# Second dense matmul with x2's columns on the partitions, and its rows turned for memory

## The diff under test

The second dense matmul swaps its operands: the weights are stationary and the activations move, so that x2 comes out with its columns on the partitions, as the gate's matmul takes it. The gate's sixteen small matmuls run at once, without transposes ahead of them. The rows that go to memory are now made by transposes and copied by VectorE, four steps beside the next chunk; those of the last chunk are made at the start of the expert stage. Buffers `attn_t`, `w_raw` and `act_f` become parts of one area, which later holds the gathered rows. Cut to its core:

```diff
             def store(c):
                 for k in range(4):
-                    sp.wait_ge(x2_out, 4 * c + k + 1)
+                    sp.wait_ge(turned_copied, 4 * c + k + 1)
...
-                    sp.dma_start(x2_dram[rows, :], x2[:, k, :]).then_inc(x2_stored, 16)
+                    sp.dma_start(x2_dram[rows, :], x2_rows[:, k, :]).then_inc(x2_stored, 16)
...
-            store(2)
...
             def outputs(c, again):
-                act.wait_ge(x2_summed, NF * c + NF)
...
                 for k in range(4):
+                    if k < 3:
+                        act.wait_ge(x2_block, 3 * c + k + 1)
+                    else:
+                        act.wait_ge(x2_summed, NF * c + NF)
                     act.activation(x2[:, k, :], x2_ps[k][:], ACT.Copy).then_inc(x2_out, 1)
...
                 if f < 4:
                     dve.wait_ge(x2_turned, 4 * c + f + 2)
-                    dve.tensor_copy(x2_t[:, :, P * f:P * f + P], turn_ps[:]).then_inc(turned_copied, 1)
+                    if f == 0:
+                        dve.wait_ge(x2_stored, 64 * c + 16)
+                    dve.tensor_copy(x2_rows[:, f, :], turn_ps[:]).then_inc(turned_copied, 1)
...
                     for x, z in ((act_hi, 0), (act_hi, 1), (act_lo, 0)):
-                        op = pe.matmul(x2_ps[k][:], x[f % 3][:, rows], weights(f, z)[:, 1, :],
+                        op = pe.matmul(x2_ps[k][:], weights(f, z)[:, 1, cols], x[f % 3],
...
+            def gate_logits(c):
...
+                for k in range(4):
                     for a in range(KD):
+                        if k == 0:
+                            pe.wait_ge(x2_out, 4 * c + a + 1)
+                        op = pe.matmul(logit_ps[:, E * k:E * k + E], x2[:, a, P * k:P * k + P], gate[:, a, :],
...
+            def rows_step(c, k):
+
+                if later(4 * c + k, 1):
+                    pe.wait_ge(turned_copied, 4 * c + k)
+                for a in range(KD):
+                    op = pe.transpose(turn_ps[:, a, :], x2[:, a, P * k:P * k + P], identity[:])
+                op.then_inc(x2_turned, 1)
...
-                    if later(c, 1) and f < 5:
-                        gate_step(c - 1, f)
+                    if later(c, 1) and f == 0:
+                        gate_logits(c - 1)
+                    if later(c, 1) and f < 4:
+                        rows_step(c - 1, f)
...
-            for f in range(5):
-                gate_step(NC - 1, f)
+            gate_logits(NC - 1)
```

In `experts`, where GpSimd's wait for the stored rows also moves behind its fetch of the fourth ring slot:

```diff
         def _(sp):
...
+            for k in range(4):
+                sp.wait_ge(x2_rowed, k + 1)
+                at = 1 + N - 512 + P * k
+                sp.dma_start(x2_dram[at:at + P, :], x2_rows[:, k, :]).then_inc(x2_stored, 16)
...
         def _(act):
+            for k in range(4):
+                act.wait_ge(x2_turned, k + 1)
+                act.activation(x2_rows[:, k, :].rearrange("p (a c) -> p a c", a=KD), rows_turned_ps[k][:],
+                               ACT.Copy).then_inc(x2_rowed, 1)
             act.wait_ge(r, 6)
...
         def _(pe):
+            for k in range(4):
+                for a in range(KD):
+                    op = pe.transpose(rows_turned_ps[k][:, a, :], x2[:, a, P * k:P * k + P], identity[:])
+                op.then_inc(x2_turned, 1)
             pe.wait_ge(r, 5)
```

More of the change, by code:

```diff
@@ L706, in dense_mlp @@
 def dense_mlp(nc, consts, tables, made, ring, w2, w_split, w_loaded, x2_stored, stage, w_parts, staged, w_in_out, xT,
-              s, b, w_gate, x2_dram, logits):
+              act_f, s, b, w_gate, x2_dram, logits):
     identity, ones = consts
@@ L734, in dense_mlp @@
         x_lo = sbuf("x_lo", [P, KD, 512], F32R)
-        act_f = sbuf("act_f", [P, 3, 512])
         act_hi = [spare[1][:, x, :] for x in range(2)] + [sbuf("act_hi2", [P, 512], F32R)[:]]
@@ L740, in dense_mlp @@
         w2_hi = spare[0]
-        x2_t = stage[:].rearrange("p a (b c) -> p (a b) c", b=2)
+        x2_rows = stage[:].rearrange("p a (b c) -> p (a b) c", b=2)
         scale = sbuf("scale_bias", [P, 2])
@@ L749, in dense_mlp @@
         (consts_in, w_hi_done, w_lo_done, x_hi_done, x_lo_done, h_ready, squared, act_done, act_hi_done,
-         act_lo_done, x2_summed, x2_out, x2_turned, turned_copied,
+         act_lo_done, x2_summed, x2_block, x2_out, x2_turned, turned_copied,
          logits_ready, logits_done, relued, w2_hi_done, w2_lo_done) = [sem(x) for x in (
              "consts_in", "w_hi_done", "w_lo_done", "x_hi_done", "x_lo_done", "h_ready", "squared",
-             "act_done", "act_hi_done", "act_lo_done", "x2_summed", "x2_out", "x2_turned",
+             "act_done", "act_hi_done", "act_lo_done", "x2_summed", "x2_block", "x2_out", "x2_turned",
              "turned_copied", "logits_ready2", "logits_done", "relued", "w2_hi_done", "w2_lo_done")]
@@ L851, in outputs @@
             def outputs(c, again):
-                act.wait_ge(x2_summed, NF * c + NF)
                 act.wait_ge(x_lo_done, KD)
                 if again:
-                    act.wait_ge(x2_stored, 64 * c + 16)
                     act.wait_ge(x2_turned, 4 * c + 1)
                 for k in range(4):
+                    if k < 3:
+                        act.wait_ge(x2_block, 3 * c + k + 1)
+                    else:
+                        act.wait_ge(x2_summed, NF * c + NF)
                     act.activation(x2[:, k, :], x2_ps[k][:], ACT.Copy).then_inc(x2_out, 1)
@@ L907, in gate_step @@
                     dve.wait_ge(x2_turned, 4 * c + f + 2)
-                    dve.tensor_copy(x2_t[:, :, P * f:P * f + P], turn_ps[:]).then_inc(turned_copied, 1)
-                if f == 5:
+                    if f == 0:
+                        dve.wait_ge(x2_stored, 64 * c + 16)
+                    dve.tensor_copy(x2_rows[:, f, :], turn_ps[:]).then_inc(turned_copied, 1)
+                if f == 4:
                     dve.wait_ge(logits_ready, c + 1)
@@ L933, in chunk @@
                         weights_lo(f + AHEAD)
-                    if later(c, 1) and 1 <= f <= 6:
+                    if later(c, 1) and 1 <= f <= 5:
                         gate_step(c - 1, f - 1)
@@ L938, in _ @@
             all_chunks(dve, chunk)
-            for f in range(6):
-                gate_step(NC - 1, f)
+            gate_step(NC - 1, 4)
         @block.tensor
@@ L965, in down @@
                         pe.wait_ge(x2_out, 4 * c)
-                    rows = slice(P * k, P * k + P)
+                    cols = slice(P * k, P * k + P)
                     for x, z in ((act_hi, 0), (act_hi, 1), (act_lo, 0)):
-                        op = pe.matmul(x2_ps[k][:], x[f % 3][:, rows], weights(f, z)[:, 1, :],
+                        op = pe.matmul(x2_ps[k][:], weights(f, z)[:, 1, cols], x[f % 3],
                                        start=f == 0 and (x, z) == (act_hi, 0), stop=f == NF - 1 and x is act_lo)
+                    if f == NF - 1 and k < 3:
+                        op.then_inc(x2_block, 1)
@@ L970, in down @@
                 op.then_inc(x2_summed, 1)
[L972 to L977, removed]
+            def gate_logits(c):
+                pe.wait_ge(consts_in, 48)
+                if later(c, 1):
                     pe.wait_ge(logits_done, c)
-                if f < 4:
+                for k in range(4):
@@ L980, in gate_step @@
                     for a in range(KD):
[L981 to L988, removed]
-                                       start=a == 0, stop=a == KD - 1)
-                    if k == 3:
-                        op.then_inc(logits_ready, 1)
+                        if k == 0:
+                            pe.wait_ge(x2_out, 4 * c + a + 1)
@@ new lines, in gate_logits @@
+                        op = pe.matmul(logit_ps[:, E * k:E * k + E], x2[:, a, P * k:P * k + P], gate[:, a, :],
+                                       start=a == 0, stop=a == KD - 1)
+                op.then_inc(logits_ready, 1)
+            def rows_step(c, k):
[4 more added lines that the diff above has]
+                op.then_inc(x2_turned, 1)
@@ L1031, in routing_constants, with experts @@
                        pattern=[[1, P]], channel_multiplier=-1).then_inc(made, 1)
-def experts(nc, consts, tables, ring, w_split, w_loaded, x2_stored, logits, x2_dram, out):
+def experts(nc, consts, tables, ring, w_split, w_loaded, x2_stored, logits, xg, xT, x2_dram, out):
     identity, ones = consts
@@ L1049, in sem @@
             return ctx.enter_context(nc.semaphore(name))
-        xg = sbuf("xg", [P, (T_MAX + 2) * DM])
+        x2 = xT[:, :, 0:512]
+        x2_rows = xT[:, :, 1024:1536]
         l_max = sbuf("l_max", [P, T_ALL])
@@ L1094, in experts @@
         y_ps = [psum(f"y_ps{x}", [P, DM]) for x in range(2)]
+        rows_turned_ps = [turn_ps, ht_ps[0], ht_ps[1], y_ps[1][:].rearrange("p (a c) -> p a c", a=KD)]
         rank_ps = h_ps[0][:, 0:T_ALL * E].rearrange("p (t e) -> p t e", t=T_ALL)
@@ L1098, in experts @@
         table_ps = y_ps[1][:, 0:3 * T_PAD].rearrange("p (k t) -> p k t", k=3)
```

(21 more changed lines are left out.)

## The computation

```python
x = attention(q, k, v, centroids)             # 1536 x 512
h = x @ moe_w_in                              # 512 -> 2048
r = np.maximum(h, 0.0)
x2 = (s * (r * r) + b) @ moe_w_out            # 2048 -> 512
logits = x2 @ w_gate                          # 512 -> 8
expert_idx = np.argmax(logits, axis=1)
gate_w = softmax(logits)[tokens, expert_idx]
for e in range(8):
    mask = expert_idx == e
    ye = np.maximum(x2[mask] @ w1[e], 0.0) @ w2[e]
    out[mask] = gate_w[mask, None] * ye
```

## Where the time went without the edit

| | before |
|---|---|
| median of 3 runs | 879.82 us (879.43 to 882.74) |
| profiled execution, its own time | 879.97 us |
| its span | 878.2 us |
| TensorE busy (matmul / weight load) | 798.1 us (91%) / 608.5 us (69%) |
| VectorE / ScalarE / GpSimd busy | 430.9 / 370.8 / 331.8 us |
| chain that ended last | PE 20%, DMA 4% (ring<-w_split) of the span |
| last matmul of x2 begins its last 12 | 619.81 us |
| first copy of the last chunk's x2 from PSUM | 622.73 us |
| last copy of logits (DVE L913) | 633.09 us |
| first instruction of the expert stage | 633.56 us |
| four transposes in the last chunk | 0.63 to 1.09 us |
| x2 rows to memory, last chunk | four issues, 8.5 us to landing (median) |

### Profiler output for the unedited kernel

How to read it: one execution, slowest core, us unless ns; L and a number is a source line. 1 busy time by engine, 2 the same in 40 slices (tenths; PEclk the granted TensorE clock), 3 DMA queues, 4 the chain that set the end, 5 groups by cost and what they waited for, 6 DMA issues and landing times. The chain is left out here.

```text
span 878.2 us, 13123 instructions
## 1 busy us (share of the span) xinstructions
PE 798.1 (91%) x3962; PEld 608.5 (69%) x3963; DVE 430.9 (49%) x728; ACT 370.8 (42%) x630; POOL 331.8 (38%) x355
## 2 busy tenths in 40 slices
PE   4589898989989898999999999999859889999995
PEld 4466565656656565888878878888748767787774
DVE  4667877878777866655444353333352111221120
ACT  4556766675766674543322233222102312223221
POOL 5446564645646653000066666640045000000043
PEclk9699999999999999999999999999759989999998
DMA  7347485868666883331277778877775999500992
GB/s 193 144 144 244 170 271 199 278 190 299 185 233 227 300 282 90 103 96 49 73 262 241 255 248 270 280 238 334 263 264 160 413 430 433 237 0 0 412 411 86
DMA packets 79211, 197.71 MB, mean 225 GB/s; under 512 B 31551, under 2 KB 41791, under 8 KB 72002
## 3 DMA queue, kind: packets, MB, share of 16 engines
q1 hardware_dynamic: 73986, 121.71, 42.1%
q0 software_dynamic: 5184, 75.50, 21.6%
HBM read 123.78 MB, written 74.45 MB: 226 GB/s over the span
## 5 line engine op out<-in xcount | busy, mean ns | idle before, releaser
L620 PEld LDWEIGHTS probs_turned_ps<-identity,probs 128*128 128x128 f32 x576 | 65.8, 142 | 89.3 <-ACT probs_t L318 30.7
L343 ACT ACTIVATE probs<-probs,low 128x768 f32<-128x768 f32 x96 | 90.0, 938 | 75.4 <-DVE probs L471 74.8
L620 PE MATMUL probs_turned_ps<-identity,probs 128*128 128x128 f32 x576 | 101.0, 286 | 22.8 <-DVE probs_t L478 17.1
L956 PE MATMUL h_ps<-x_hi,ring 128*128 128x512 f32 x336 | 113.2, 398 | 0.0
L874 ACT ACTIVATE act_f<-act_f,scale_bias 128x512 f32<-128x512 f32 x48 | 39.2, 817 | 172.0 <-DVE act_f L928 172.0
L471 DVE TENSOR_SCALAR_CACHE_REDUCE probs<-work_ps 128x768 f32<-128x768 f32 x96 | 91.3, 951 | 34.6 <-PE work_ps L555 33.8
L555 PE MATMUL work_ps<-k,q 128*128 128x384 f32 (+1 forms) x384 | 95.2, 374 | 12.8 <-DVE q L434 6.2
L284 POOL TENSOR_TENSOR w_parts<-w_raw,w_parts 128x1024 fp32r<-128x1024 f32 x42 | 100.2, 2385 | 7.7 <-POOL w_parts L281 7.5
L1323 DVE TENSOR_TENSOR in_place<-ht_ps,h_hi 128x512 fp32r<-128x512 f32 x32 | 22.1, 692 | 152.8 <-ACT h_hi L1210 152.8
L1392 PE MATMUL h_ps<-ring,xg_hi 128*128 x256 | 86.0, 418 | 6.5 <-DMA ring<-w_split 3.7
L926 DVE TENSOR_SCALAR act_f<-h_ps 128x512 f32<-128x512 f32 x48 | 33.1, 690 | 108.8 <-PE h_ps L956 108.8
(11 more groups left out here) (188 smaller groups left out, 1337.1 us busy)
## 6 DMA issues: line engine op xcount, KB each, us to landing
ring<-w_split POOLq DMA_DIRECT2D x16, 4096.0 KB, 17.5
w_split<-w_parts SPq DMA_DIRECT2D x40, 1024.0 KB, 5.0
w_raw<-in_moe_w_dram SPq DMA_DIRECT2D x40, 512.0 KB, 5.9
attn_t<-in_moe_w_dram SPq DMA_DIRECT2D x48, 256.0 KB, 3.0
w_split<-ring SPq DMA_DIRECT2D x48, 256.0 KB, 2.1
w_split<-attn_t SPq DMA_DIRECT2D x48, 256.0 KB, 2.5
w_raw<-in_moe_w_in_dram SPq DMA_DIRECT2D x16, 256.0 KB, 2.8
w_raw<-in_moe_w_out_dram SPq DMA_DIRECT2D x16, 256.0 KB, 3.1
```

The lines of the kernel that those rows point to most:

```text
L343: act.activation(probs[e][:, t, :], probs[e][:, t, :], ACT.Exp, bias=low[e][:, t:t + 1], scale=-1.0, accum_out=sums[e][:, t:t + 1]).then_i ...
L620: op = pe.transpose(pt[c][:, P * t:P * t + P], probs[e][:, 3 * c + t, P * block_no:P * block_no + P], identity[:])
L956: op = pe.matmul(h_ps[f % 2][:], weights(f, z)[:, 0, cols], x[:, a, :], start=a == 0 and (z, x) == (0, x_hi), stop=a == KD - 1 and z == 1)
```

## On the chip

Slower: a run takes 2.3% more time than it did.

| | before | after |
|---|---|---|
| median of 4 runs | 880.91 us (879.43 to 882.74) | 899.27 us (898.11 to 903.63) |
| ratio, 95% interval | | 1.0226 (1.02 to 1.0251) |
| profiled execution, span | 879.97 us, 878.2 us | 899.89 us, 898.2 us |
| TensorE busy, matmul / weight load | 798.1 / 608.5 us | 799.7 / 607.8 us |
| first load of w2 pieces issued | 435.40 us | 467.40 us |

What follows compares the result with a forecast made beforehand. Beside TensorE, the w2 stream (SP, GpSimd, DMA) was taken to bound the kernel, without slack. Its delay puts the first gather behind four fetches, the experts' first turn 13 us late: 880 + 13 = 893 us, range 883 to 898.

Steps and rivals of the forecast that it cites:

- The late stream: First w2 load, behind chunk 0's store: slides from 435.40 to near 468.5 us; first ring fetch slides 33 us, to about 621.5.
- no slack: w2 stream of SP, GpSimd and DMA: first ring fetch waited for a store, not TensorE, so any delay passes on.
- The stage's end: Close of the dense stage: third fetch must wait for the first, yet the stage still closes near 634.5 us.
- The store of the last chunk's rows: Before the first gather: forecast names no wait for this store, only fetches, putting the gather near 664 us.
- four fetches in line: Ring fetches on GpSimd's queue, 10 us per 4 MB: end near 662 us, first gather lands behind them near 664.
- The transposes ahead of the routing: Start of expert stage: 16 transposes precede the count, +3 us, row numbers at about 649 us.
- The gain of 6.5 us: Last chunk's serial ladder, 622.7 to 633.1 us: shrinks by about 6.5 us with the gate's logits moved ahead.
- The chance of the other side: Weight stream catches up or starts sooner: 6.5 us gained, 3 lost to transposes, 876 us; chance of faster 0.08.

## Looking back

### Why the prediction was right in kind and short in size

The prediction said slower, 893 us, 883 to 898. Measured were 899.27 us, 18.4 us more than before where 13 were forecast, just outside the range. The main cause of the loss is a late start of the expert weights' stream, shown from both sides. With the first w2 loads put back ahead of the row store, the changed kernel took 884.27 us, 1.0062 of before instead of 1.0226. With that delay alone, and nothing else of the change, the kernel before took 892.82 us, 1.0144.

**The late stream: right.** The forecast moved the first w2 load from 435.4 to 468.5 us, because SP issues it behind a store that now waits for turned rows. It came at 467.40 us. The first 4 MB fetch of ring weights was put at 621.5 us and came at 616.27: the stream ran 148.9 us from first load to first fetch, where it had run 153.1. One reading went too far: the forecast left the stream no slack. That holds for the first fetch only. In the kernel before, the second waited 6.07 us and the third 21.66 us for TensorE:

```profile
617.53 0.54 POOL L790 DMA_DIRECT2D ring<-w_split  x1 [21.66 <-PE x_ps L968]
```

So of the 27.8 us by which the first fetch slid, 11.9 us reached the third (617.53 to 629.42 us).

**The stage's end: the step that failed.** The forecast's "the dense stage still closes near 634.5 us" took the stage to be over once GpSimd had issued its third fetch. It closed at 648.74 us, though the fetch was issued at 629.42; the fetch landed 18.9 us after issue, at 648.3 us. With the block's closing drain on GpSimd left out, the expert stage began 0.53 us after the third fetch was issued (631.27 us on GpSimd, 630.97 us on TensorE). So the close waits until GpSimd's fetches have landed. In the kernel before this was free: the third fetch, issued at 617.53 us, landed 13.6 us later, and VectorE was busy until 633.28 us anyway.

**The store of the last chunk's rows: a term put at nothing, and what made the time come out higher than forecast.** The forecast had four fetches in line end near 662 us, the first gather land behind them near 664 and TensorE's first turn, which waits for that gather, come 13 us late, at 664.3 us. The fourth fetch landed at 662.9 us (13.7 us after its issue at 649.21), so 662 was met, but by luck: the first fetch was 5.2 us ahead of the forecast, and the four took 46.6 us from first issue to last landing where 40 were put down, the fourth being issued only after the stage had closed. The first turn came at 669.44 us, 18.15 us later than before; by then 15.2 us had been lost at the stage's begin. What the sum lacks is the wait of the first gather, which was not held by its own queue but by the store of the last chunk's rows, on SP's queue. These rows landed at 665.0 us, the gather was issued at 665.88, and the turn followed 3.56 us later. From the landing of the fourth fetch to the turn it took 6.5 us where the forecast had 2.3: 4.2 of the 5.1 us by which the turn missed the forecast.

Either wait alone is enough to hold the experts up. With the drain left out, and the expert stage begun at 630.97 us, the rows' store alone kept the first turn at 666.65 us, and the kernel took 896.49 us. With the stream held back in the kernel before, where the rows had landed in time, the stage's end alone put it at 666.53 us, and the kernel took 892.82 us, which is the time that was forecast, by another path than the one forecast. Whether, without the store's wait, the gather would have waited behind the fourth fetch as forecast is not shown.

In the changed kernel, 649 to 668 us, the DMA strip (busy tenths and GB/s in 40 slices, then the queues) shows the rows' stores behind the fourth fetch:

```profile
DMA  0009401939909929459199099004999920000009
GB/s 0 0 4 966 138 0 69 897 138 414 690 0 746 427 82 880 211 224 880 69 457 716 0 815 358 0 0 155 397 410 414 384 104 0 0 0 0 0 0 138
...
q0 software_dynamic: 160, 4.26, 61.2%
q1 hardware_dynamic: 578, 1.05, 14.8%
```

A slice is 0.475 us. The fetch moves up to about 661 us; the six slices from 155 to 104 GB/s that follow sum to 0.89 MB, of the 1.05 MB that SP's queue moved. So most of the rows' data moved only when the fetch was over. GpSimd's packets hold 27 KB (4.26 MB in 160), SP's 1.8 KB (1.05 MB in 578). The Trainium skill, page "DMA: Bandwidth & Descriptors", section "Queues, rings and completion order", says that each DMA engine takes turns between its queues one packet at a time. By that rule, an estimate: 160 large packets let 160 of the 578 small ones through, 0.29 MB; the trace's 0.16 MB is of that order.

**The transposes ahead of the routing: somewhat too large.** 3 us were put down for them, against 1.80 us in the traces (13.32 instead of 11.52 us from the stage's begin to the row numbers).

**The gain of 6.5 us from a shorter end of the dense stage: nearly right, but not reached.** These rows are from the changed kernel with the w2 loads put back ahead of the row store:

```profile
621.62 2.90 PE L970 MATMUL x_ps<-ring 128*128 128x512 f32 x12
622.59 2.57 ACT L859 ACTIVATE area<-x_ps 128x512 f32<-128x512 f32 x4 [3.38 <-PE x_ps L970]
629.33 0.19 DVE L916 COPY gate_logits<-logit_ps 128x32 f32<-128x32 f32 x1 [9.39 <-PE logit_ps L985]
```

From the begin of the last twelve matmuls of x2 to the end of the logits' copy it takes 7.9 us (621.62 to 629.52) where it took 13.5 (619.81 to 633.28), so 5.6 us were won. The first copy out of PSUM now starts while these matmuls still run, so the stretch has to be measured from the matmuls and not from that copy. The sixteen small matmuls took 4.93 us there, where they take 3.63 us beside the next chunk. But the stage stayed open until 632.10 us, 12.8 us after its third fetch was issued (the fetch landed 12.4 us after issue), and the experts' work began only 1.5 us earlier than before. The transposes and the wait for the rows' store took that back: first turn at 652.59 us against 651.29.

**Behind the first turn.** The span grew by 20.0 us, 1.85 more than the first turn was late. Most of that is the first tile: its first eighteen matmuls of the up projection took 7.22 us instead of 5.92. The windows view of each kernel, 6 to 9 us after the first turn, shows them at different clocks; the granted clock stands in the third column from the right. Before:

```profile
657.29:660.29 3.00, 3.00 (x17) 2.47 (x16) 0.00 (x0) 0.60 (x1) 2.39 (x3) 1.00 0.71 190
```

After:

```profile
675.44:678.44 3.00, 3.00 (x9) 2.36 (x8) 0.00 (x0) 0.60 (x1) 2.02 (x2) 0.53 0.62 190
```

The clock was still near 1.2 GHz where before it had reached 2.4 GHz. Why it rose later stays open. TensorE had stood still for 20.2 us before the expert stage, and with the stream held back in the kernel before, where it stood still there too, the same eighteen matmuls took 6.90 us. But with the w2 loads put back in the changed kernel it stood still for only 2.85 us there, and they took 7.10 us, so the long standstill is not needed for it.

How the part that the late stream does not explain, some 0.6 to 0.8% of the time, splits among the transposes ahead of the count, the rows' store ahead of the gather and the slow first tile was read from traces and not isolated.

**The chance of the other side.** The way to a faster kernel, at 876 us, needed the weight stream to start early. With an early stream made by hand the kernel still took 884.27 us against 880.02, so this change was not faster even then.

### What to carry to other kernels

When a store is made to wait for later data, look at what its engine issues behind it: an in-order queue hands the delay to everything that follows, even to work that no engine on the page seems to wait for. A stage that fetches for the next one pays for these fetches at its end, if its close waits for them to land; give each such fetch its landing time, not its issue time. A small store that the next step needs should be issued before large fetches start, and its landing time be taken from a row where fetches run beside it; no run here tries that order in the changed kernel.

### What the runs showed of the hardware that was not expected

A 256 KB store of rows landed 2.3 us (median) after issue at 433 us in the kernel before, with no fetch beside it. It took 8.5 us (median) beside one 4 MB fetch, 12.2 us (median) behind the fourth fetch after the change, and up to 27 us with GpSimd's drain left out, where two fetches were under way and a third was issued some 5 us later, though stores and fetches are issued on different queues. And GpSimd's drain at the end of a block held all engines for 18.78 us after its last instruction, until the fetch had landed, 18.9 us after its issue.
